# The last network's a and b products by Strassen's seven products over two blocks of 768 tokens, with attention's reciprocals taken once a head

**Trace summary.** One profiled execution on the slowest core, in us unless ns is written; L12 is line 12 of the kernel. 1 busy time (PEld: TensorE's weight loads), 2 busy tenths in 40 slices (PEclk: granted clock), 3 DMA queues, 4 the chain that ended last, 5 costly groups with the idle time before them and its releaser, 6 DMA issues.

```text
span 778.1 us, 13696 instructions
## 1 busy us (share of the span) xinstructions
PE 749.8 (96%) x4312; PEld 670.6 (86%) x4312; DVE 530.9 (68%) x1091; ACT 443.0 (57%) x884; POOL 170.3 (22%) x223
## 2 busy tenths in 40 slices
PE   7999999999999898999999998999999999999995
PEld 5899999999999887899999996888888888888884
DVE  6999989999999887888888885433454334643322
ACT  4787888778788664677777774324343233432310
POOL 8384434544546316100000000000010000010001
PEclk9999999999999996999999999999999999999999
DMA  4252222323221405756666664322333323342001
GB/s 127 73 187 80 70 74 76 81 68 88 71 76 43 137 11 167 249 193 210 215 206 210 213 209 146 97 96 82 115 115 125 106 82 106 115 132 81 1 1 54
DMA packets 66198, 89.27 MB, mean 115 GB/s; under 512 B 6816, under 2 KB 48736, under 8 KB 66144
## 3 DMA queue, kind: packets, MB, share of 16 engines
q1 hardware_dynamic: 62688, 79.15, 33.4%
q0 software_dynamic: 3456, 9.44, 3.6%
HBM read 74.52 MB, written 6.29 MB: 104 GB/s over the span
## 4 chain that ended last, share of the span: by engine, by line
PE 90%; DVE 6%; issue 1%; DMA 1%; ACT 1%; POOL 0%; POOLq 0%; ACTq 0%; DVEq 0%
PE PTP L1561 25%; PE SP L1561 12%; PE OT L1416 8%; PE SP L1384 8%; PE PTP L1573 7%; PE SP L1580 7%; PE PTP L1435 6%; PE PTP L1574 3%; PE SP L1581 3%; PE PRB L1338 3%; PE OT L1401 3%; PE PRB L1313 2%; DVE FR L919 2%; DVE AR L1025 1%; DVE FR L992 1%
## 5 line engine op out<-in xcount | busy, mean ns | idle before, releaser
L932 DVE TENSOR_TENSOR FR<-AR,FR 128x1024 fp32r<-128x1024 f32 (+3 forms) x191 | 180.9, 959 | 154.3 <-ACT FR L753 124.2
L1561 PE MATMUL PTP<-FR 128*128 128x512 f32 x864 | 203.1, 391 | 3.0 <-DVE FR L932 3.0
L1561 PEld LDWEIGHTS PTP<-FR 128*128 128x128 f32 x864 | 163.2, 189 | 37.3 <-issue 3.3
L753 ACT ACTIVATE FR<-AR 128x1024 fp32r<-128x1024 f32 x114 | 118.4, 1053 | 0.2 <-DMA AR<-in_moe_w_a_dram 0.2
L648 POOL DMA_INDIRECT out_dram<-AR x12 | 11.7, 975 | 447.0 <-DVE AR L1280 445.2
L1561 PE MATMUL SP<-FR 128*128 128x512 f32 x432 | 103.6, 389 | 0.0
L684 ACT ACTIVATE FR<-PTP 128x384 fp32r<-128x384 f32 x188 | 82.7, 496 | 31.7 <-PE PTP L1435 31.4
L670 ACT ACTIVATE AR<-SP,AR 128x768 f32<-128x768 f32 x95 | 95.0, 1000 | 7.2 <-DVE AR L982 5.4
L992 DVE TENSOR_TENSOR FR<-PTP,FR 128x384 fp32r<-128x384 f32 x186 | 94.6, 550 | 2.9 <-ACT FR L684 2.3
L1561 PEld LDWEIGHTS SP<-FR 128*128 128x128 f32 x432 | 81.1, 188 | 16.8
L1025 DVE TENSOR_REDUCE AR<-SP 128x1 f32<-128x768 f32 x96 | 91.3, 951 | 5.5 <-PE SP L1384 3.9
(11 more groups left out here) (150 smaller groups left out, 951.2 us busy)
## 6 DMA issues: line engine op xcount, KB each, us to landing
AR<-in_moe_w_dram SPq DMA_DIRECT2D x64, 512.0 KB, 4.3
AR<-in_moe_w_a_dram SPq DMA_DIRECT2D x18, 512.0 KB, 3.4
AR<-in_moe_w_b_dram SPq DMA_DIRECT2D x18, 512.0 KB, 3.4
AR<-in_moe_w_out_dram SPq DMA_DIRECT2D x18, 512.0 KB, 4.3
FR<-FR SPq DMA_DIRECT2D x32, 192.0 KB, 2.7
AR<-in_q_dram SPq DMA_DIRECT2D x16, 192.0 KB, 2.5
AR<-in_k_dram SPq DMA_DIRECT2D x16, 192.0 KB, 2.4
AR<-in_v_dram SPq DMA_DIRECT2D x16, 192.0 KB, 2.4
```

What stands on the lines that cost most here:

```text
L753: act.activation(ring(c)[0], RAW[c % NRAW], ACT.Copy).then_inc(chunk_hi, 1)
L932: return dve.tensor_tensor(out, a, b, op)
L1561: ins = pe.matmul(ps, l, r, start=first and m == 0, stop=last and m == 2)
```

**Old kernel.**

| | value |
|---|---|
| median of three runs | 781.03 us (780.4 to 782.75) |
| the profiled execution's own time | 779.76 us |
| its span | 778.1 us |
| mean granted TensorE clock | 0.985 of full speed |
| busy TensorE (PE) | 749.8 us, 96% |
| busy VectorE (DVE) | 530.9 us, 68% |
| busy ScalarE (ACT) | 443.0 us, 57% |
| busy GpSimd (POOL) | 170.3 us, 22% |
| chain that ended last | PE 90%, DVE 6%, the rest under 2% each |

**Reference program.**

```python
attn_out = _attn_ref(q, k, v, proj)                          # (2, 8, 768, 64)
x = attn_out.transpose(0, 2, 1, 3).reshape(1536, 512)
x = _moe_ref(x, w_gate, w_output_gate, w1, w2)                # (1536, 512), one of 8 experts a token

def _moe2_ref(x, w_a, w_b, w_out):                            # last network
    a = x @ w_a                                               # w_a, w_b: (512, 1536)
    b = x @ w_b
    return (a * b @ w_out).astype(np.float32)                 # w_out: (1536, 512)
```

**Change tried.** The 1,536 tokens are taken in two blocks of 768, and w_a and w_b in pairs of 256 columns (12 pairs in all). In a pair, a for 256 columns and 768 tokens is seen as a 2x2 block product over halves of the 512 features, of the 256 columns and of the 768 tokens, and made from seven products instead of eight; b likewise. The combinations of x are made once a block by VectorE and GpSimd, those of the weights by GpSimd for every pair into a chunk of their own, which ScalarE and VectorE split like any other chunk. Each of the seven products is 2 `product` calls of 384 columns (6 matmuls) into one bank for a and one for b. ScalarE copies the first product out, and VectorE adds or subtracts the other six into the four quarters, multiplies the quarters of a by those of b, and makes the low parts. The output matmuls (12 `product` calls of 512 columns a pair) stand between the a and b units, into six banks. The ring has nine slots.
In attention the reciprocals of a head's six tiles are taken together, and GpSimd splits the four early weight chunks in the last two heads.
The old bodies of `slot` on ScalarE, VectorE and TensorE go out; they stand in the listing above and are left out of the diff here.

```diff
-        NRING = 10
+        NRING = 9
         NRAW = 4
         TW = 224
         XC = N + TW
         KF = F // P
         NF = FF // P
-        NBLK = N // 512
+        NSB, TH = 2, N // 4
+        NPR = FF // 256
+        PAIRS = NSB * NPR
         UNITS = E * KF
-        SLOTS = NBLK * NF
         NCE = E * KF
-        NCM = SLOTS // 2 * 3
...
+        NCM = PAIRS * 5
         NCH = NCE + NCM
...
+        XO = [[take_fr(2, TH) for _ in range(2)] for _ in range(7)]
+        GS = [[take_fr(TH) for _ in range(2)] for _ in range(4)]
...
+        CQ = [AR[:, (o := take_a(TH)):o + TH] for _ in range(4)]
+        a_c2, a_u3 = a_xt + 2 * TH, a_xt + 6 * TH
+        U2, U3 = ([AR[:, (o := take_a(TH)):o + TH] for _ in range(2)] for _ in range(2))
+        c22 = AR[:, (o := take_a(TH)):o + TH]
+        a_t4 = take_a(1024)
+        OUT = [YT[:, k, 0:512] for k in range(KC)] + [AR[:, (o := a_t4 + n * 512):o + 512] for n in range(2)]
+        assert at_a[0] <= a_yt
+        def x_parts(sb):
+            return [YT[:, 2 * j:2 * j + 2, (2 * sb + c) * TH:(2 * sb + c + 1) * TH] for j in range(2) for c in range(2)]
+        def x_mix(sb, n):
+            at = {4: a_t1, 2: a_u3 if sb == 0 else a_yt, 3: a_c2 if sb == 0 else a_yt + XC, 6: a_t4}[n]
+            return carve(AR, at, [2, TH])
...
+                if c >= NCE and (c - NCE) % 5 in (1, 3):
+                    return
                 if c >= NRAW:
                     wait_split(sp, c - NRAW)
+                    if c - NRAW >= NCE and (c - NRAW - NCE) % 5 in (0, 2):
+                        d = c - NRAW + 1
+                        sp.wait_ge(w_in[d % NRAW], 16 * (d // NRAW + 1))
...
-            for c in range(2):
-                split_early(c)
             with pool.Fori(1, NH // 2 - 1) as hp:
                 for u in range(2):
                     head(2 * hp + u, u)
             for u in range(2):
-                split_early(2 + u)
                 head(NH - 2 + u, u)
+                split_early(2 * u)
+                split_early(2 * u + 1)
...
+            def sums(i, s):
+                c = NCE + 5 * i + 2 * s
+                n = 4 * (2 * i + s)
+                pool.wait_ge(w_in[c % NRAW], 16 * (c // NRAW + 1))
+                wait_split(pool, c + 1 - NRAW)
+                w = RAW[c % NRAW].rearrange("p (k f) -> p k f", k=KC)
+                a11, a12, a21, a22 = (w[:, 2 * j:2 * j + 2, f * P:(f + 1) * P] for f in range(2) for j in range(2))
+                s1, s2, s3, s4 = (RAW[(c + 1) % NRAW][:, m * 256:(m + 1) * 256].rearrange("p (k f) -> p k f", k=2) for m in range(4))
+                pool.tensor_tensor(s1, a21, a22, ALU.add).then_inc(mixed, 1)
+                pool.tensor_tensor(s3, a11, a21, ALU.subtract).then_inc(mixed, 1)
+                pool.wait_ge(mixed, n + 1)
+                pool.tensor_tensor(s2, s1, a11, ALU.subtract).then_inc(mixed, 1)
+                pool.wait_ge(mixed, n + 3)
+                pool.tensor_tensor(s4, a12, s2, ALU.subtract).then_inc(mixed, 1)
+                pool.wait_ge(mixed, n + 4)
+                pool.engine_nop().then_inc(w_in[(c + 1) % NRAW], 16)
+            def x_differences(sb):
+                b11, b12, b21, b22 = x_parts(sb)
+                t3, t4 = x_mix(sb, 3), x_mix(sb, 6)
+                pool.tensor_tensor(t3, b22, b12, ALU.subtract).then_inc(x_sum_p, 1)
+                if sb:
+                    sums(NPR * sb + 1, 0)
+                pool.wait_ge(x_sum_p, 3 * sb + 1)
+                pool.tensor_tensor(t4, t3, b11, ALU.add).then_inc(x_sum_p, 1)
+                pool.wait_ge(x_sum_p, 3 * sb + 2)
+                pool.tensor_tensor(t4, t4, b21, ALU.subtract).then_inc(x_sum_p, 1)
+            def scatter(sb):
+                for o in range(6):
+                    pool.wait_ge(o_scaled, 6 * sb + o + 1)
+                    i = 6 * sb + (o + 3) % 6
+                    pool.indirect_dma_start(out, bass.IndirectOffsetOnAxis(ap=tok_i[:, i:i + 1], axis=0), OUT[o], None).then_inc(o_st[o], 16)
+            for i in range(2):
+                for s in range(2):
+                    sums(i, s)
+            pool.wait_ge(dve_clear, 1)
+            x_differences(0)
+            for i in range(2, NPR + 1):
+                for s in range(2):
+                    sums(i, s)
+            x_differences(1)
+            sums(NPR + 1, 1)
+            scatter(0)
+            for i in range(NPR + 2, PAIRS):
+                for s in range(2):
+                    sums(i, s)
+            scatter(1)
...
+            def x_high(sb, n, done=x_hi):
+                if n in (0, 1, 5):
+                    src = x_parts(sb)[{0: 0, 1: 2, 5: 3}[n]]
+                else:
+                    src = x_mix(sb, n)
+                    if n in (3, 6):
+                        act.wait_ge(x_sum_p, 3 * sb + (1 if n == 3 else 3))
+                    else:
+                        act.wait_ge(x_sum, 2 * sb + 2)
+                need(act, b_ps, 7 * (NPR * sb - 1) + n + 1)
+                act.activation(XO[n][0], src, ACT.Copy).then_inc(done, 1)
+            act.wait_ge(y_sum, 4 * E - 2)
+            x_high(0, 0)
+            act.wait_ge(y_sum, 4 * E)
+            x_high(0, 1)
             def again():
                 act.wait_ge(extra_done, 1)
+                x_high(0, 0, x_again_hi)
+                x_high(0, 1, x_again_hi)
             extra_windows(act, window, again)
...
+            def pair(i):
+                def chunk(n):
+                    for c in next_chunk(i, n):
+                        chunk_high(c)
+                def operands(at, *ns):
+                    if i == at:
+                        for n in ns:
+                            x_high(0 if at == 0 else 1, n)
+                def product_high(q):
+                    p = i - 1 if q == 3 else i
+                    if p < 0:
+                        return
+                    act.wait_ge(g_done, 4 * p + q + 1)
+                    need(act, o_ps, 4 * p + q - 3)
+                    act.activation(GS[q][0], CQ[q], ACT.Copy).then_inc(g_hi, 1)
+                if i < PAIRS:
+                    for s, (ps, done) in enumerate(((a_ps, a_act), (b_ps, b_act))):
+                        act.wait_ge(ps, 7 * i + 1)
+                        act.activation(U2[s], PTP[:, s, 0:TH], ACT.Copy).then_inc(done, 1)
+                    operands(0, 2)
+                    operands(0, 3, 4)
+                product_high(3)
+                if i == PAIRS:
+                    return
+                chunk(1)
+                product_high(0)
+                operands(0, 5, 6)
+                operands(NPR - 1, 0, 1)
+                operands(NPR, 6)
+                chunk(2)
+                product_high(1)
+                chunk(3)
+                operands(NPR - 1, 2)
+                product_high(2)
+                chunk(4)
+                chunk(5)
+                operands(NPR - 1, 3, 4, 5)
+            for i in range(PAIRS + 1):
+                pair(i)
...
-                    c = (1 - u) * NQ + g * GT
-                    dve.tensor_scalar(rden[:, g * GT:(g + 1) * GT], rsum[:, c:c + GT], 1e-9, None, ALU.add).then_inc(recs, 1)
-                    dve.wait_ge(recs, 2 * n + 1)
-                    dve.reciprocal(rrec[:, g * GT:(g + 1) * GT], rden[:, g * GT:(g + 1) * GT]).then_inc(recs, 1)
+                    c = (1 - u) * NQ
+                    dve.wait_ge(probs, NQ * h)
+                    dve.tensor_scalar(rden, rsum[:, c:c + NQ], 1e-9, None, ALU.add).then_inc(recs, 1)
+                    dve.wait_ge(recs, 2 * h - 1)
+                    dve.reciprocal(rrec, rden).then_inc(recs, 1)
                 def scaled_group():
                     if not within(h - 1, 0, NH):
                         return
-                    dve.wait_ge(recs, 2 * n + 2)
+                    dve.wait_ge(recs, 2 * h)
                     dve.wait_ge(fin, n + 1)
...
                 if t == 5:
                     shift()
                     low_parts()
-                    reciprocals()
                     scaled_group()
...
+            def x_sums(sb):
+                b11, b12, b21, b22 = x_parts(sb)
+                t1, t2 = x_mix(sb, 4), x_mix(sb, 2)
+                tt(t1, b12, b11, ALU.subtract).then_inc(x_sum, 1)
+                dve.wait_ge(x_sum, 2 * sb + 1)
+                tt(t2, b22, t1, ALU.subtract).then_inc(x_sum, 1)
+            def x_low(sb, n, high=x_hi, low=x_lo):
+                if n in (0, 1, 5):
+                    src = x_parts(sb)[{0: 0, 1: 2, 5: 3}[n]]
+                else:
+                    src = x_mix(sb, n)
+                dve.wait_ge(high, 7 * sb + n + 1)
+                tt(XO[n][1], src, XO[n][0].bitcast(f32), ALU.subtract).then_inc(low, 1)
...
+            x_sums(0)
+            def scale_out(sb, *os):
+                for o in os:
+                    if o % 3 < 2:
+                        dve.wait_ge(o_tile, 4 * sb + o // 3 * 2 + o % 3 + 1)
                     else:
-                        dve.wait_ge(o_tile, 3 * blk + t + 1)
```

(197 more changed lines are left out.)

135 lines of the change are left out of this document (35 added, 100 removed).

**After the run.** Change in run time: +2.6%.

| | before | after |
|---|---|---|
| median | 781.21 us (780.4 to 782.75, 4 runs) | 801.29 us (800.41 to 803.23, 4 runs) |
| ratio to before, 95% interval | | 1.0258 (1.0231 to 1.0284) |
| span of the profiled execution | 778.1 us | 798.7 us |
| mean granted clock | 0.985 | 0.976 |
| busy PE, DVE, POOL | 749.8, 530.9, 170.3 us | 744.6, 646.2, 269.8 us |

The change made the kernel 2.6% slower. TensorE is busy for 5 us less, VectorE for 115 us more and GpSimd for 100 us more. In the kernel before, the last network's first matmul starts at 474.56 us, not at about 486 us as said above; in the kernel after it starts at 479.00 us.

What follows compares the result with a forecast made beforehand. The prediction took TensorE alone to bound the last network. Its terms, -20 + 9 + 5 + 3 - 1.5, were summed to about -5 us, giving 775.5 us, range 761 to 786 us, with 0.62 for faster by over 0.3%.

Steps and rivals of the forecast that it cites:

- TensorE alone bounds the last network before: Last network, kernel before: TensorE alone sets the time, busy all through 510 to 700 us; VectorE works less than half.
- Seven products of 384 columns in place of eight take 20 us off: Last network's a and b matmuls: 14.7 us for 16.3 a pair, 1.6 to 1.7 us less, about 20 over 12 pairs.
- At the turn of each pair TensorE waits 0.8 us: After the sixth b unit: TensorE wants the bank at 2.8 us, gets it at about 3.7; 9 us in eleven pairs.
- The first pair loses 5 us, the middle 3 us: First pair: VectorE's combined x and low parts lose 5 us; middle: second block's x parts and six output scalings, about 3.
- The attention edits give 1 to 2 us back: Attention: its edits give back 1 to 2 us, since TensorE is nearly full there too; 1.5 in the sum.
- The strongest way to the other side: All twelve pairs: VectorE's waits on its results and ScalarE's high parts add 0.8 us each, so VectorE paces them: 785 us.

**Why the prediction was wrong.**

The forecast was 775.5 us, faster, with a range up to 786 us; the kernel took 801.3 us, slower than before by 20 us.

**Main cause.** The seven products give TensorE 15 us less to do, and what they need from VectorE and GpSimd costs more than that, most of it where each block of 768 tokens starts. There VectorE makes the combined x and its low parts while GpSimd adds and subtracts in SBUF too, and each holds the other up: two sums and a multiply took VectorE 5.76 us beside GpSimd and 2.42 us with GpSimd's sums left out, and a GpSimd sum of 256 columns, 0.74 us otherwise, took 1.59 us beside VectorE's low parts. TensorE waited 3.3 us twice for the PSUM bank that its next product goes to, and in the profile of the kernel after it ran part of the time at 1.2 GHz behind both waits: four units (24 matmuls of 384 columns) took 7.20 us where they took 4.79 us without the long wait. A pair here is 256 columns of the two weight matrices, six pairs a block. The first pair took 27.7 us where the steady pace gives 17.8 (24.11 less the output matmuls that it has not yet got), a loss of 9.9 us, and the three pairs around the second block's start lost 83.6 - 3 x 24.11 = 11.3 us. With GpSimd's sums all but left out the kernel took 788.9 us, 12.4 us less, all of it in these places; the steady pairs did not change. The other costs are the wait at each pair's turn, 9.6 us, and smaller ones, below. The part of the clock differs between executions: with the attention edits undone the same wait of 3.3 us at the second block was followed by full speed.

Point by point:

- *TensorE alone bounds the last network before.* Right: it was busy for 190 us on end.
- *Seven products of 384 columns in place of eight take 20 us off.* The direction was right, the size was not. The forecast took 0.175 and 0.227 us a matmul from stretches with one kind of matmul each. In the new order, 6 matmuls for a, 3 for the output, 6 for b, they take 0.177 and 0.233 us. A pair is 23.24 us against 24.48 us for three old slots of 8.16 us, which is 15 us over twelve pairs. (An old slot is 128 columns for 512 tokens, so three make the same work as one pair.)
- *At the turn of each pair TensorE waits 0.8 us, since VectorE has a weight chunk ahead of the seventh read.* Right: the loss was 0.87 us, 9.6 us in eleven turns. With that one low part put behind the two reads of the seventh products the kernel took 791.6 us, and a pair 23.2 us.
- *The first pair loses 5 us, the middle 3 us.* This is the step that failed. Only VectorE's durations were added, each as long as it is alone in SBUF (7 us for two sums and five low parts, which is about 0.96 us for 768 columns); in the first pair two x sums took 3.48 us, in the middle the sums and the multiply 5.76. Nor was the clock behind the waits counted. The terms came out at 9.9 and 11.3 us, 13 us more than forecast. With all x sums left out the first pair fell to 23.0 us and the three pairs to 78.4 us, so some 5 us a place are these sums with their waits and the clock behind them. In the first pair 1.57 us more are a wait of TensorE for which the profile names no releaser (1.1 to 1.7 us in four of the six other profiles of such kernels, 0.2 us or none in two). The rest of the loss, with the low parts of x, the scalings and the missing output work, was not measured by itself.
- *The attention edits give 1 to 2 us back.* Wrong in sign. With both undone the kernel took 797.3 us, 4.0 us less; by the traces 2.0 us of that came before the last network and the other half in it, where the code was the same and the clock was low for less time. One set of reciprocals a head for six tiles is less work for VectorE (89.6 against 91.7 us busy between 100 and 200 us), yet a head takes 16.98 us instead of 16.86. Which wait that 0.12 us goes into was not settled. And the weight splits in the last two heads put a GpSimd operation of 2.34 us beside the routing, where an operation of 48 columns took VectorE 2.08 us instead of 0.21.
- *The end was not counted.* Six output tiles leave one after the other, 1.28 us apart on GpSimd's queue, where four did: 1.9 us.
- *The sum.* The forecast's own terms, -20 + 9 + 5 + 3 - 1.5, give 4.5 us less, 776.5 us; the stated time is 1 us lower.

The sum by the traces: -14.9 (matmuls) + 9.6 (turns) + 9.9 + 11.3 (starts of the blocks) + 4.4 (later start; 2.0 of it went with the attention edits) + 1.9 (end) - 1.7, which the kernel before lost in its own start of the last network (295.5 us against 36 x 8.16, with a clock of 0.53 from 474 to 477 us), is 20.5 us; the spans differ by 20.6 us.

The strongest way to the other side that the forecast named, 0.8 us more lost in every pair on VectorE's waits for its own results, is not what happened: the steady pairs lost 0.87 us and no more. The kernel got slower by another road.

With the low part moved, the attention edits undone and VectorE's x sums of the second block made earlier, the kernel took 781.4 us, ratio to before 1.0009 (0.9994 to 1.0024). In its trace the seven products still take 15 us off TensorE, and what is left eats that: some 9.8 us in the first pair (26.7 against 16.9 us without any wait), 5.5 in pairs six to eight (75.2 against 3 x 23.24), and 3.1 in the later start and the longer end of the last network, less the 1.7 us of the kernel before.

**What to carry to other kernels.**

A transform that saves matmuls pays in element-wise operations. Count them not by their mean share of an engine but at the two places where they bunch: the turn of a loop, where it matters which operation stands ahead of the read that frees a PSUM bank, and the start of a block, where the operands are made with no matmuls to hide them. Work handed to GpSimd cost nothing here in the steady pairs, which stayed at 24.1 us without it, and much where VectorE was on two SBUF operands; so place it where VectorE reads PSUM or waits. A shorter list of small operations is no gain in itself: measure the loop's period, not the busy time.

**What the runs showed of the hardware.**

VectorE's operations on two SBUF operands stretch beside GpSimd's, by more than twofold (0.95 us to 2.5 us for 768 columns), and a small one can be held for about the length of GpSimd's operation (0.21 to 2.08 us beside one of 2.34 us). Which of the two starts first matters: at the first block VectorE's sum at 482.06 us took 0.96 us, GpSimd's, begun 0.07 us behind it, 2.60, and VectorE's next 2.49. An operation with one operand in PSUM was not slowed: 30 of 384 columns ran wholly beside a GpSimd operation and took 542 to 558 ns. A few rows of the kernel after, with GpSimd at work throughout (two operations of 384 columns from PSUM take 1.01 us here, one from SBUF 0.73 instead of 0.56, one of 768 columns 1.49 instead of 0.95):

```profile
500.32 0.73 POOL L684 TENSOR_TENSOR AR<-AR 128x256 f32<-128x256 f32 x1
500.74 0.73 DVE L1046 TENSOR_TENSOR AR<-AR 128x384 f32<-128x384 f32 x1
...
501.01 1.05 POOL L686 TENSOR_TENSOR AR<-AR 128x256 f32<-128x256 f32 x1
501.38 1.49 DVE L1046 TENSOR_TENSOR FR<-AR,FR 128x768 fp32r<-128x768 f32 x1
...
502.14 1.34 POOL L688 TENSOR_TENSOR AR<-AR 128x256 f32<-128x256 f32 x1
...
502.80 1.01 DVE L1046 TENSOR_TENSOR AR<-PTP,AR 128x384 f32<-128x384 f32 x2
```

The groups from 490 us on (busy us, mean ns) show 553 ns for 384 columns from PSUM and 611 ns in the mean for the same size from SBUF alone:

```profile
L1046 DVE TENSOR_TENSOR AR<-PTP,AR 128x384 f32<-128x384 f32 x142 | 76.0, 553 | 69.7 <-PE PTP L1771 68.5
...
L1046 DVE TENSOR_TENSOR AR<-AR 128x384 f32<-128x384 f32 x48 | 29.3, 611 | 4.9
...
L1046 DVE TENSOR_TENSOR AR<-AR 128x768 f32<-128x768 f32 x2 | 5.0, 2522 | 0.0
```

The Trainium skill (GPSIMD Engine Reference, Key points) says that GpSimd shares its SBUF interfaces with VectorE and contends with VectorE instructions that have two SBUF inputs. By that rule the operations that read PSUM keep their time and the SBUF ones do not, and the traces agree: 384 columns from PSUM stay at 553 ns in the mean, while 768 columns from SBUF take 2,522 ns where they take 0.95 us alone.

In the kernel after, TensorE's granted clock fell behind the waits of 3.32 us (0.50 from 488 to 494 us, 0.60 from 628 to 632 us) and of 2.25 us (0.74 from 660 to 664 us), and it stayed at 1.00 behind the 0.67 us waits of the steady pairs. The kernel without GpSimd's sums had waits of 1.1 and 1.7 us at the first block's start and a clock of 1.00 through it. The length of a wait does not settle it: with the attention edits undone the same waits of 3.32 and 2.23 us in the sixth and eighth pairs were followed by full speed, and with the x sums made earlier a wait of 2.67 us was followed by 0.61. So what the long waits cost differs between executions. The Trainium skill (TensorE: Matmul & The Clock Gate, What's actually happening) describes a gate with the two levels 1.2 and 2.4 GHz that is released by activity; the stretches at 0.50 and 1.00 here agree.
